# Retention decays applied to the attention result on VectorE instead of to q on GpSimd

### Which function is being tuned?

```python
state = gamma * state + einsum('bhd,bhe->bhde', k[:, :, t], v[:, :, t])
y[:, :, t] = scale * einsum('bhd,bhde->bhe', q[:, :, t], state)
...
theta = x @ w_theta
zr, zi = x * cos(theta), x * sin(theta)
u = x + w_tok_r @ zr + w_tok_i @ zi
x = u + maximum(u @ w_ch, 0)
...
h = gelu(x @ w_in)
x = x + (u_half * (w_sg @ layernorm(v_half) + b_sg)) @ w_out
```

### What does the change do?

q is no longer scaled: TensorE reads it as loaded, from a buffer of three slots, and VectorE multiplies the decays into the result while it moves it from PSUM to x. ScalarE makes xh from x in SBUF. GpSimd makes the low halves of the mix's first two weight tiles in steps 11 and 12 of its loop instead of 3 and 4. The first loads are issued in another order, k of chunk 0 and the identity go through SyncE's queue, and the bias is loaded later.

```diff
-            load_scores(0)
+            load_q(0)
+            load_kT(0)
+            sp.dma_start(k_in[:, 0, :], k[0, 0]).then_inc(k_arrived[0], 16)
+            load_q(1)
+            load_kT(1)
             sp.dma_start(v_in[:, 0, :], v[0, 0]).then_inc(v_arrived[0], 16)
-            load_scores(1)
-            load_values(1)
-            for n in range(DT):
+            load_k(1)
+            sp.dma_start(ydec[:, :, :, :], y_decay).then_inc(ydec_in, 16)
+            load_v(1)
+            for n in range(2):
                 load_weight(n)
-            for i in range(IN_SLOTS, NCH):
-                load_scores(i)
-                load_values(i)
-                if i == IN_SLOTS:
+            sp.dma_start(ident[:, :], identity).then_inc(ident_in, 16)
+            load_q(2)
+            load_kT(2)
+            for n in range(2, DT):
+                load_weight(n)
+            load_k(2)
+            load_v(2)
+            for i in range(3, NCH):
+                load_q(i)
+                load_kT(i)
+                load_k(i)
+                load_v(i)
+                if i == 3:
                     for n in range(DT, DT + PRE):
                         load_weight(n)
-                    sp.dma_start(bias[:, :], b_sg).then_inc(late_in, 16)
...
# tensor: scores(i) and carried(i) read q_in in place of qs
-                pe.wait_ge(q_ready, i + 1)
+                pe.wait_ge(q_arrived[i % Q_SLOTS], 16 * (i // Q_SLOTS + 1))
...
# tensor: theta(i)
-                if i == 0:
-                    pe.wait_ge(wtheta_ready, DT)
...
                 for m in range(DT):
+                    if i == 0:
+                        pe.wait_ge(wtheta_ready, m + 1)
...
# scalar
-            def store_x(i):
-                y = ypair[:, :, 0:2 * P].rearrange("p r (j t) -> p r j t", j=2)
-                act.wait_ge(y_done, i + 1)
+            def round_x(i):
+                act.wait_ge(x_stored, i + 1)
                 if i >= 2:
                     act.wait_ge(theta_done, i - 1)
-                act.activation(xh[:, i % 2, :].rearrange("p (j r t) -> p r j t", r=2, j=2), y, ACT.Copy).then_inc(xh_ready, 1)
-                act.activation(x[:, :, i * P:(i + 1) * P].rearrange("p (j r) t -> p r j t", r=2), y,
-                               ACT.Copy).then_inc(x_stored, 1)
+                act.activation(xh[:, i % 2, :].rearrange("p (m t) -> p m t", m=DT), x[:, :, i * P:(i + 1) * P],
+                               ACT.Copy).then_inc(xh_ready, 1)
...
# vector
+            def store_x(i):
+                if i == 0:
+                    dve.wait_ge(ydec_in, 16)
+                dve.wait_ge(y_done, i + 1)
+                y = ypair[:, :, 0:2 * P].rearrange("p r (j t) -> p r j t", j=2)
+                dve.tensor_tensor(x[:, :, i * P:(i + 1) * P].rearrange("p (j r) t -> p r j t", r=2), y, ydec[:, :, :, :],
+                                  ALU.mult).then_inc(x_stored, 1)
...
             masks(1)
+            store_x(0)
             split_wtheta(0)
+            split_x(0)
             split_wtheta(1)
-            split_x(0)
-            state(1)
             split_wtheta(2)
             split_wtheta(3)
+            state(1)
             masks(2)
...
                 if i <= NCH:
-                    split_x(i - 1)
+                    store_x(i - 1)
                 if i >= 3:
                     imaginary(i - 3)
+                if i <= NCH:
+                    split_x(i - 1)
                 if i + 1 < NCH:
                     masks(i + 1)
-                if i == NCH - 1:
+                if i == NCH:
                     for r in range(EARLY):
                         split(r)
...
# gpsimd
-            scale_q(0)
             scale_k(0)
             for i in range(NCH + 2):
                 if i + 1 < NCH:
-                    scale_q(i + 1)
                     scale_k(i + 1)
-                if 3 <= i < 3 + PRE:
-                    split_weight(i - 3)
+                if NCH - 1 <= i < NCH - 1 + PRE:
+                    split_weight(i - NCH + 1)
```

### What did one profiled run look like?

How to read it: one execution, slowest core, us unless ns; L and a number is a source line. 1 busy time by engine, 2 the same in 40 slices (tenths; PEclk the granted TensorE clock), 3 DMA queues, 4 the chain that set the end, 5 groups by cost and what they waited for, 6 DMA issues and landing times.

```text
span 358.3 us, 6561 instructions
## 1 busy us (share of the span) xinstructions
PE 348.3 (97%) x2594; PEld 326.8 (91%) x2594; DVE 256.0 (71%) x339; ACT 160.9 (45%) x269; POOL 171.2 (48%) x123
## 2 busy tenths in 40 slices
PE   7788999999999999999999999999999999999996
PEld 5667788889999999999999998998899999999996
DVE  4858999994779886999746451791587499993614
ACT  1547676788523203455352332666219847233000
POOL 4456975715897880386052634398970038000000
DMA  7965474620492300031061305033530000000404
GB/s 276 392 244 174 123 225 135 231 87 2 122 330 99 112 2 0 2 117 31 0 202 35 88 31 176 0 98 103 166 91 8 2 0 22 2 1 2 159 16 177
DMA packets 19759, 36.58 MB, mean 102 GB/s; under 512 B 2321, under 2 KB 7569, under 8 KB 19729
## 3 DMA queue, kind: packets, MB, share of 16 engines
q1 hardware_dynamic: 19152, 35.53, 30.6%
q10 hardware_dynamic: 576, 0.63, 0.5%
HBM read 33.00 MB, written 3.15 MB: 101 GB/s over the span
## 4 chain that ended last, share of the span: by engine, by line
PE 89%; POOL 5%; issue 3%; DMA 1%; ACTq 0%; DVE 0%; POOLq 0%
PE bank L623 57%; PE ypair L623 19%; PE bank L594 6%; POOL qs L1153 2%; PE ypair L568 2%; PE bank L526 2%; DMA k_in<-in_k 1%; POOL ks L1165 1%; PE bank L581 1%; PE bank L542 1%; PE ypair L558 1%; POOL zr L1172 1%; POOL wtok L1179 0%; DVE x L1126 0%; ACTq L717 0%
## 5 line engine op out<-in xcount | busy, mean ns | idle before, releaser
L623 PE MATMUL bank<-wtok,ring 128*128 128x384 f32 x216 | 39.2, 334 | 0.0
L623 PEld LDWEIGHTS bank<-wtok,ring 128*128 128x128 f32 x216 | 37.6, 188 | 0.1
L623 PE MATMUL bank<-sgop,ring 128*128 128x384 f32 x198 | 35.8, 335 | 0.0
L964 DVE TENSOR_TENSOR ring<-zr,ring 128x512 fp32r<-128x512 f32 x24 | 31.2, 1329 | 6.2 <-ACT ring L772 5.9
L623 PE MATMUL bank<-aop,ring 128*128 128x384 f32 x198 | 35.4, 334 | 0.0
L623 PEld LDWEIGHTS bank<-sgop,ring 128*128 128x128 f32 x198 | 34.3, 188 | 0.5 <-DVE ring L964 0.5
L1184 POOL TENSOR_TENSOR sgop<-stage,sgop 128x768 fp32r<-128x768 f32 (+1 forms) x11 | 22.8, 2099 | 24.6 <-ACT sgop L805 24.6
L623 PEld LDWEIGHTS bank<-aop,ring 128*128 128x128 f32 x198 | 34.4, 188 | 0.0
L964 DVE TENSOR_TENSOR ring<-x,ring 128x768 fp32r<-128x768 f32 x16 | 21.1, 1334 | 18.6 <-ACT ring L772 18.6
L772 ACT ACTIVATE ring<-x 128x768 fp32r<-128x768 f32 x16 | 13.3, 842 | 28.3 <-PE bank L623 28.2
L1153 POOL TENSOR_TENSOR qs<-q_in,qdec 128x512 f32<-128x512 f32 x12 | 16.5, 1374 | 17.6 <-PE ypair L568 7.5
(11 more groups left out here) (154 smaller groups left out, 887.3 us busy)
## 6 DMA issues: line engine op xcount, KB each, us to landing
stage<-in_w_sgT SPq DMA_DIRECT2D x9, 384.0 KB, 3.1
q_in<-in_qT SPq DMA_DIRECT2D x12, 256.0 KB, 3.8
kT_in<-in_kT SPq DMA_DIRECT2D x12, 256.0 KB, 4.1
v_in<-in_v SPq DMA_DIRECT2D x12, 256.0 KB, 2.7
outT<-x SPq DMA_DIRECT2D x16, 192.0 KB, 1.9
k_in<-in_k SPq DMA_DIRECT2D x11, 256.0 KB, 4.3
stage<-in_w_tok_rT SPq DMA_DIRECT2D x6, 384.0 KB, 5.1
stage<-in_w_sgT SPq DMA_DIRECT2D x12, 192.0 KB, 2.5
```

Source lines behind the costliest of these rows:

```text
L623: mm = pe.matmul(banks[p.bank0 + n][:, 0:cols], still[a], move[w], start=(k == 0 and j == 0 and (p.name not in ("tok", "sg") or p.fresh)), ...
L964: dve.tensor_tensor(ring[:, r % RING, 1, 0:n], src, ring[:, r % RING, 0, 0:n], ALU.subtract).then_inc(split_lo, 1)
```

### How fast was the old version?

| | before |
|---|---|
| time, median of 3 runs | 360.05 us (360.03 to 360.12) |
| the profiled execution | 360.07 us |
| its span | 358.3 us |
| TensorE (PE) busy | 348.3 us, 97% |
| VectorE (DVE) busy | 256.0 us, 71% |
| GpSimd (POOL) busy | 171.2 us, 48% |
| ScalarE (ACT) busy | 160.9 us, 45% |
| PE busy in 0 to 9, 9 to 18, 18 to 27, 27 to 36 us | 6.39, 6.86, 7.91, 7.90 us |
| PE and DVE busy in 54 to 63 us | 9.00 and 8.93 us |
| POOL busy in 72 to 81 us | 1.51 us |
| granted clock of TensorE | 1.00 in every stretch |

### Did it help?

The kernel needs nearly the same time, 0.27% less.

The changed kernel takes 359.25 us (median of 8 runs, 358.18 to 359.69) against 360.11 us before (359.96 to 360.36): ratio 0.9973, 95% interval 0.9962 to 0.9984, 0.86 us faster. Six of the eight runs have a mean granted clock of 0.994 or 0.995 and take 359.12 to 359.69 us, two have 1.000 and take 358.18 and 358.76. The profiled run (359.39 us, span 357.7, clock 0.994) is of the former kind.

The account below looks back on a forecast made before the run. TensorE was taken to bound the kernel from about 41 us on, waiting on inputs before. About 2 us earlier, nearly 4.15 recovered, about 1.1 given back: gain 5.0, forecast 355.0 us, range 353.7 to 357.0.

Parts of the forecast that it names:

- the early gain: Retention stage, up to the steady rounds: earlier first round plus recovered waits less what is given back, 5.0 us in all.
- 2 us before the first transpose: Start of the retention stage: the first round on TensorE comes about 2 us earlier.
- nearly 4.15 of waits recovered: Rounds one to four of the retention stage: TensorE's waits total 4.15 us, nearly all recovered.
- 1.1 given back: Early retention stage: about 1.1 us lost because store_x(1) stands behind masks(2) on VectorE and holds the carried product.
- VectorE's load: Retention rounds: VectorE gains a 0.68 us multiply per chunk, loses stretching (magnitude 1.16 us beside POOL's q multiply, 0.45 without).
- The rival of a 7.1 us VectorE round: Nothing given back to VectorE, whose round paces eight rounds: 8 us lost against 5 gained, about 363 us; slower: 0.06.
- The step that failed: Retention rounds: TensorE needs the store within 3.34 us of the outputs' end; expected 2.0 to 3.0 us after.
- The low halves: Low halves of the first mix tiles go into a stretch where POOL (GpSimd) was idle; no size given.

### Why was the prediction wrong?

I predicted 355.0 us (353.7 to 357.0) and 90% for faster; it is 359.25 us, faster by 0.86 us instead of 5. The direction was right; the size was not.

The main cause: the early gain is there in full (4.95 us), and 4.3 us of it are lost again in the last two rounds of the attention stage, because VectorE's store of the last chunk (now on the path to TensorE) stands in program order behind a fraction that waits for ScalarE and a magnitude that GpSimd's low half stretches to 1.55 us. With that one store put ahead of the two and nothing else changed, 3.5 of the 4.3 us came back and the kernel took 356.70 us. With the store ahead in every round and GpSimd's low halves early it took 355.55 us, inside the range that I had given.

- The early gain. I forecast 2 us before the first transpose, nearly 4.15 of waits recovered and 1.1 given back, 5.0 in all. The transpose of chunk 10 came 4.95 us earlier (73.42 against 78.37). The first transpose is 1.83 us earlier (13.62 against 15.45), and the four rounds behind it took 24.75 us instead of 27.88, 3.13 less, where my terms give 3.05. TensorE waited 0.45 us for the second store, less than the 1.1. With the old order of loads, on the kernel with the last store ahead, the transpose of chunk 10 came at 76.30 instead of 73.38: the loads carry 2.9 us of it.

- VectorE's load. I said that it gains 0.68 us a chunk and gets stretching back. That held: it is busy 248.2 us instead of 256.0, and 7.64 of 9 us instead of 8.93 in the middle. The rival of a 7.1 us VectorE round, about 363 us, did not come. The Trainium skill ("SBUF — State Buffer", Who interferes with whom) says that a VectorE instruction with at most one SBUF input outside the two-port modes does not contend with GpSimd, while in a two-port mode whichever of the two engines comes second is blocked for the whole instruction of the other. The traces agree in the first: the store, which reads PSUM and one SBUF tile, took 0.69 us also where it ran from 73.50 to 74.19 beside a multiply of GpSimd (73.15 to 74.45), in the run with the last store ahead, and 0.68 or 0.69 in every row read. They fit the second, if the magnitude runs in such a mode, which no row says: it took 0.43 to 0.45 us alone and 1.55 when GpSimd's low half ran from 74.45 to 76.29, and ended at 76.58, 0.29 us behind it.

- The step that failed: "TensorE now needs the store within 3.34 us (transpose and theta) of the end of the outputs; I expect it 2.0 to 3.0 after." That put what the later store costs TensorE at nothing. I worked it out from a full round of 6.09 us and applied it to all. In full rounds it held: the outputs of chunk 10 ended just before the transpose at 68.45, and their store ran from 70.16 to 70.84, 2.4 us after. But the last rounds are shorter. They have no scores and no state product, 4.97 us from the transpose of chunk 9 to that of chunk 10, and then only transpose and theta (3.25 us). VectorE and ScalarE form a loop from store to store (xh, sin, xn, cos, rounding, fraction, magnitude, store), and it took 6.34 us in these rounds (70.16 to 76.50), 1.1 of it the stretching of the magnitude. With only GpSimd's low halves moved early it took 5.21 us (71.92 to 77.13), and TensorE still waited 0.58 us. Behind full rounds of 6.1 us the store kept within its 3.34 us; behind one of 5 us it did not. The last store ended at 77.18, 3.8 us after the outputs.

- What TensorE needed was not x alone, either. By x, the transpose of chunk 11 could have begun at 77.18, 0.5 us later than theta of chunk 10 allows (73.42 + 3.25 = 76.67). It began at 78.99, since it also waits for xn of chunk 10 (the transposed x, which ScalarE copies out of PSUM), and ScalarE writes that behind xh of chunk 11 and the sine. Before the change xh came straight from PSUM, and no store of VectorE stood before it.

- The low halves. I wrote that they "go into a stretch where POOL was idle". POOL was idle there (1.51 of 9 us), but VectorE was not, and its magnitudes were on the path: 0.89 and 1.55 us instead of 0.45. Put back early alone, they gave 359.40 us: the transpose of chunk 10 to the mix took 7.62 us instead of 10.78, while TensorE waited 0.46 and 1.26 us for stores in the middle. With the last store ahead and the low halves late, TensorE no longer waited for xn, but the stretch from the transpose of chunk 10 to the mix took 7.27 us against 6.46 with both moved: the stretched magnitude then delays xl of chunk 11, which theta needs. So the low halves do cost time wherever TensorE waits for what stands behind the stretched magnitude, be it a store or an xl. With the store ahead in every round and the low halves early that stretch took 6.46 us, and TensorE waited nowhere in the middle.

- A term that I did not have: the clock. After 2.16 us of idle time of TensorE the granted clock fell to 0.50 (1.2 GHz), and from the start of theta of chunk 11 to the mix it took 4.41 us (79.79 to 84.20). With the gap filled by unused matmuls the clock stayed at 1.00, that theta took 2.82 us (80.17 to 82.99), and transpose and theta together 3.63 us instead of 5.21: 1.58 us. So the late loss of 4.3 us is 2.3 of waiting for xn, 1.6 of clock, and 0.4 of waiting for xl of chunk 11, which ended at 79.68, just before theta began.

The range was too narrow for what it rested on: steady rounds read well, and no row of the last two rounds carried forward.

### What carries over to other kernels?

When work moves onto an engine whose results the bottleneck waits for, follow its program order through the first and the last rounds of the pipeline, not through a steady round alone: the loop of the helper engines has to fit behind the shortest round, too. Put the instruction that the bottleneck waits for ahead of those that wait for other engines, or that another engine can stretch; here the place of the last store was worth 2.5 us, and that of every store together with GpSimd's low halves early 3.7. A piece of side work that is moved into an engine's idle time still costs where it shares something with an engine on the path.

### What did the runs show that I had not expected?

- After 2.16 us of idle time in TensorE, behind 59 us without a gap of over 0.2 us, the granted clock of the profiled run was 0.50 from 80.4 to 83.6 us; six of eight runs show the lower mean clock and two do not. The length of the gap does not decide it alone: a gap of 2.35 us at 18.7 to 21.1 us, with the old order of loads, left the clock of that profiled run at 1.00. So did a gap of 0.58 us at the place of the 2.16.
- VectorE took twelve multiplies more (8.2 us) and was busy 7.8 us less. The largest drops are zi (15.5 to 9.0 us) and xl (14.6 to 9.0), which both read two SBUF tiles. I put them down to GpSimd's missing multiplies, by the rows beside and without one; no run shows it apart.
- From its first matmul of the mix to the end of the span the kernels before and after took 273.5 us, the six variants 273.75 to 273.91. The difference arises in the first 12 us of the mix: the same group of its matmuls begins 11.46 us after the first in the kernels before and after, and 11.77 to 11.92 us in the variants. I have no cause for it.
